# Attention and two expert layers on one core: one activation table set, a slot inversion in fp32r, and four PSUM banks for a first transpose

## The chip, the cores and the metric

The kernel runs on one core of a Trainium2 chip. The metric is the device time of one execution in microseconds (us). Three timed executions of the kernel before took 674.22, 668.58 and 673.66 us, so their median is 673.66 us.

## The reference, cut to what matters

The program chains a decaying linear attention and two mixture-of-experts layers over the same 1536 rows of 512 numbers.

```
x = attention(q, k, v, lam)                    # 2 batches, 8 heads, 768 positions
# first layer: one expert per row
logits = norm(x) @ norm(emb).T / tau           # 1536 x 8
e = argmax(logits); gate = softmax(logits)[e]
x = gate * (relu(x @ w1[e]) @ w2[e])           # w1 512x1024, w2 1024x512, 8 experts
# second layer: two experts per row
noisy = x @ w_gate + log1p(exp(x @ w_noise)) * noise
top2 = two best of noisy; g = softmax(noisy[top2])
out = sum over the two: g_k * (relu(x @ w1b[e_k]) @ w2b[e_k])
```

Everything is float32. The kernel keeps that accuracy in its large matrix products by splitting each factor into an fp32r part and a remainder, and adding three products.

## The kernel before, in words

The code is written by hand: every engine has its own instruction list, and semaphores order them. Nothing is planned by a scheduler, so an instruction waits for its own semaphores and for all that stands ahead of it on its engine. In time the program has five stages: the attention (to about 80 us), the routing of the first layer, its expert loop, a middle stage that reads x back and routes the second layer, and the second expert loop.

**Routing.** VectorE finds each row's expert, and two matrix products (`count`, L788 and L789) count the rows. `route(s)` (s is 0 for the first layer, 1 for the second) then gives each of the 128 x 12 rows (24 tiles of 128 for two experts a row) a slot: a chunk of 224 (s = 0) or 416 (s = 1) rows that share an expert, cut into 2 or 4 row tiles of 112 or 104 rows. The slots must be inverted: for each place in each tile, which row goes there. That is done by matrix products of one-hots (`invert`, L799). For each of the NT = 12 or 24 row groups, VectorE makes a one-hot of the place within the tile (`at_row`, L1117, one instruction per group, bf16, 112 or 104 columns). One instruction for all groups makes the one-hot of the tile (`at_tile`, L1109, 28 or 60 columns per group), and two more multiply it by the row id's low part (`lane`, L1112) and high part (`first_of`, L1113), since bf16 can't hold a whole id. TensorE loads `at_row[t]` as weights and streams the two halves of `id_at_tile[t]`: two products per group, 24 or 48 in all, summed in one bank. PE takes the groups by threes, on the semaphore `row_spread`. VectorE casts the sum to `source` (L1121), GpSimd uses it to gather rows of x from DRAM into `xrow` (L377), and TensorE runs three `keep_warm` products (L932) meanwhile.

**The turn of a chunk.** Each row tile of x, gathered, is transposed by TensorE (`turn_x`, L810, four transposes) into one PSUM bank (`xt_ps`, bank 3). ScalarE rounds it into `xTh` (`x_split_hi`, L555), and VectorE subtracts to get `xTl` (`x_split_lo`, L1165). Since there is one bank, `turn_x` waits on `x_lo` for the tile before it. The first product of the first layer (L834) waits for the last tile's `x_lo`. In the loops, the next chunk's tiles are turned between products of the second layer; only a stage's first chunk (g = 0) has nothing beside it.

**The expert loops.** L834 to L836 are the three products of the first matrix, L853 to L855 (s = 0) and L873 to L875 (s = 1) those of the second. ScalarE and VectorE apply relu, split the result and split the weights of the next expert (L571, L1026).

**The middle stage.** Twelve tiles of x are read back and transposed (`turn_x2`, L912), copied by ScalarE (`keep_x2`, L658), and multiplied by the gate weights (`score_gates`, L920) by groups of four tiles. For each of the three groups ScalarE runs `soften` (L668): Abs, Exp and Ln one after the other. Its order is: eight tiles kept, then alternately four more kept with `soften(0)` ahead of them, `soften(1)`, `soften(2)`, and an Exp (L676). VectorE's loop over the groups is `keep_logits2(i)`, `scale_logits(i)` (L1250, L1251; it gives `soften(i)` its input), and then, for the group before, `add_noise(i-1)` (L1258 to L1261, after `soften(i-1)`), `best` (L1050) and `best_at` (L1055). After the last group `route(1)` follows.

**Activation tables.** ScalarE evaluates Sqrt, Exp and Ln from a table set in force. No line of the kernel before loads one: loads are put in by the compiler where the next function needs another set. Copy, Square, Abs and Relu lie in every set used here. ScalarE's order after the attention is: Sqrt of the norms (L544), two casts of weights (L547), and an Exp that waits for `gate_in` (L549).

Of the kernel before, what the change touches and what calls it, by code (L numbers as in the profile page):

```python
# [16 lines left out]
ALU = mybir.AluOpType  # L17
# [3 lines left out]
F32R = mybir.dt.float32r  # L21
BF16 = mybir.dt.bfloat16
# [3 lines left out]
P = 128  # L26
# [3 lines left out]
def moe_pipeline(nc, q_in, lam, emb, tau, gates, noise, w1, w2, out):  # L30

    TT = q_in.shape[0]
# [5 lines left out]
    KD = D // P  # L38
# [20 lines left out]
    with ctx:  # L59
        def sb(name, shape, dt=F32, at=ctx):  # L60
            return at.enter_context(nc.sbuf_tensor(name, shape, dt))

        def sem(name):
            return ctx.enter_context(nc.semaphore(name))
# [15 lines left out]
        ranker = sb("ranker", [P, P], F32R)  # L80
        iota = sb("iota", [P, P])
        iota_e = iota[:, 0:E]
        row_iota = [sb(f"row_iota{s}", [P, P], BF16) for s in range(2)]
        far = [sb(f"far{s}", [P, E]) for s in range(2)]
        lane = sb("lane", [P, 1])
        first_of = sb("first_of", [P, 2 * TT], BF16)
        scan_on = [sb(f"scan_on{s}", [P, E, k * TT]) for s, k in enumerate(TOPK)]
        zeros = sb("zeros", [P, D])

# [66 lines left out]
        am = [sb(f"am{b}", [P, 2, HP, P], at=att) for b in range(2)]  # L156
        att.close()
        inv = ExitStack()
        at_tile = sb("at_tile", [P, 2 * TT, COLS[1]], BF16, at=inv)
        id_at_tile = sb("id_at_tile", [P, 2 * TT, 2, COLS[1]], BF16, at=inv)  # L160
        at_row = sb("at_row", [P, 2 * TT, P], BF16, at=inv)
        inv.close()
        mid = ExitStack()
        x2T = sb("x2T", [P, 8, KD, P], at=mid)
# [23 lines left out]
        pool_passed = sem("pool_passed")  # L188
        rooted, chosen, counted, routed = sem("rooted"), sem("chosen"), sem("counted"), sem("routed")
        gate_in, gate_exp = sem("gate_in"), sem("gate_exp")  # L190
        id_spread, row_spread, inverted, source_kept = (sem(n) for n in ("id_spread", "row_spread", "inverted", "source_kept"))
        picked, out_picked = ([sem(f"{n}{s}") for s in range(2)] for n in ("picked", "out_picked"))
        gate_picked, target_kept = sem("gate_picked"), sem("target_kept")
        yrow_free = [sem(f"yrow_free{r}") for r in range(RT[0])]
# [37 lines left out]

        scores_ps = [[banks[2 * b + i] for i in range(2)] for b in range(2)]
        out_ps, upd_ps, turn_ps, lg_ps = banks[4], banks[5], banks[6], banks[7]
        h_ps, xt_ps, y_ps, yrow_ps = banks[0:3], banks[3], banks[4:6], banks[6:8]
        rank_ps, count_ps, inv_ps, lg2_ps = banks[6], banks[7], banks[5], banks[5]

        def w1_at(lo, k, j):
# [112 lines left out]
        def _(pool):  # L351
# [6 lines left out]
            nc.gpsimd.iota(lane[:, :], pattern=[[0, 1]], base=1, channel_multiplier=1,  # L358
                           allow_small_or_imprecise_dtypes=True)
            nc.gpsimd.iota(first_of[:, :], pattern=[[0, 2], [P, TT // 2], [P * TT // 2, 2]], base=0, channel_multiplier=0,  # L360
                           allow_small_or_imprecise_dtypes=True)
            pool.wait_ge(pool_step, 2)
            nc.gpsimd.affine_select(out=ident[:, :], in_=ident[:, :], compare_op=ALU.not_equal, fill=1.0, base=0,
# [138 lines left out]
        def _(act):  # L502
# [39 lines left out]
                    nc.scalar.copy(piece(c)[0], raw[c]).then_inc(rounded[0], 1)  # L542
            act.wait_ge(x_sq, TT)
            nc.scalar.activation(norm[:, 0, :], ssq[:, :], ACT.Sqrt).then_inc(rooted, 1)  # L544
            for c in LATE:
                act.wait_ge(raw_in[0][c], 16)
                nc.scalar.copy(piece(c)[0], raw[c]).then_inc(rounded[0], 1)  # L547
# [3 lines left out]
            def x_split_hi(s, g, r):  # L551

                n = TR[s]
                act.wait_ge(x_turned[s], g * RT[s] + (r + 1))
                nc.scalar.copy(xTh[:, :, r * n:(r + 1) * n],  # L555
                               xt_ps[:, 0:KD * n].rearrange("p (k t) -> p k t", k=KD)).then_inc(x_hi[s], 1)

            def relu_hi(s, g, j):

# [120 lines left out]
        def _(pe):  # L680
# [110 lines left out]
            def invert(s):  # L791

                n = TOPK[s] * TT
                pe.wait_ge(id_spread, s + 1)
                for t in range(n):
                    if t % 3 == 0:
                        pe.wait_ge(row_spread, TT // 3 * s + t // 3 + 1)
                    for c in range(2):
                        last = pe.matmul(inv_ps[0:TR[s], 0:COLS[s]], at_row[:, t, 0:TR[s]], id_at_tile[:, t, c, 0:COLS[s]],  # L799
                                         start=(t == 0 and c == 0), stop=(t == n - 1 and c == 1))  # L800
                last.then_inc(inverted, 1)

            def turn_x(s, g, r):

                n = TR[s]
                pe.wait_ge(x_in[s][r], g * 16 + 16)
                if not (type(g) is int and g * RT[s] + r == 0):
                    pe.wait_ge(x_lo[s], g * RT[s] + r)
                for k in range(KD):
                    last = pe.transpose(xt_ps[:, k * n:(k + 1) * n], xrow[r][0:n, k * P:(k + 1) * P], ident[0:n, 0:n])  # L810
                last.then_inc(x_turned[s], 1)

            def turn_y(g, r):
# [140 lines left out]
        def _(dve):  # L954
            steps = [0]

            def step(ins):

                steps[0] += 1
                ins.then_inc(dve_step, 1)  # L960
                dve.wait_ge(dve_step, steps[0])
# [6 lines left out]
            n = 1  # L968
# [96 lines left out]
            def route(s):  # L1065
# [12 lines left out]
                def flat(t):  # L1078
# [25 lines left out]

                step(nc.vector.tensor_scalar(col_f[:, 0, 0:NT], slot_f[:, 0:NT], 1.0 / T, float(3 << 22), ALU.mult, ALU.add))
                step(nc.vector.tensor_scalar(col_f[:, 1, 0:NT], col_f[:, 0, 0:NT], -float(3 << 22), None, ALU.add))
                nc.vector.scalar_tensor_tensor(out=row_f[:, 0:NT], in0=col_f[:, 1, 0:NT], scalar=-float(T),
                                               in1=slot_f[:, 0:NT], op0=ALU.mult, op1=ALU.add)
                step(nc.vector.tensor_tensor(out=at_tile[:, 0:NT, 0:G], in1=iota[:, 0:G].unsqueeze(1).to_broadcast([P, NT, G]),  # L1109
                                             in0=col_f[:, 1, 0:NT].unsqueeze(2).to_broadcast([P, NT, G]),  # L1110
                                             op=ALU.is_equal))
                nc.vector.tensor_scalar(id_at_tile[:, 0:NT, 0, 0:G], at_tile[:, 0:NT, 0:G], lane[:, 0:1], None, ALU.mult)  # L1112
                nc.vector.tensor_tensor(out=id_at_tile[:, 0:NT, 1, 0:G], in0=at_tile[:, 0:NT, 0:G],  # L1113
                                        in1=first_of[:, 0:NT].unsqueeze(2).to_broadcast([P, NT, G]),
                                        op=ALU.mult).then_inc(id_spread, 1)
                for t in range(NT):
                    last = nc.vector.tensor_scalar(at_row[:, t, 0:T], row_iota[s][:, 0:T], row_f[:, t:t + 1], None, ALU.is_equal)  # L1117
                    if t % 3 == 2:
                        last.then_inc(row_spread, 1)
                dve.wait_ge(inverted, s + 1)  # L1120
# [39 lines left out]
            def x_split_lo(s, g, r):  # L1160

                n = TR[s]
                part = slice(r * n, (r + 1) * n)
                dve.wait_ge(x_hi[s], g * RT[s] + (r + 1))
                nc.vector.tensor_tensor(out=xTl[:, :, part], in0=xt_ps[:, 0:KD * n].rearrange("p (k t) -> p k t", k=KD),  # L1165
                                        in1=xTh[:, :, part], op=ALU.subtract).then_inc(x_lo[s], 1)

            def relu_lo(s, g, j):
# [180 lines left out]
```

## Time and profile before

| | |
|---|---|
| median of three timed runs | 673.66 us |
| profiled execution, its time | 676.59 us |
| its span, first to last instruction | 674.8 us |
| mean granted TensorE clock (1.0 is full) | 0.95 |
| busy: TensorE products / VectorE / ScalarE / GpSimd | 598.3 / 354.6 / 261.3 / 192.1 us |
| chain of work that ended last | TensorE 84%, DMA 5%, VectorE 5%, ScalarE 2%, issue 2% |

The profiled execution is 1.79 us longer than its span, and 2.9 us longer than the median run. A busy time is a sum over the whole span, so it does not tell which stage waits for what; the chain and the timeline of a stage do. An engine that stands idle off the chain costs nothing.

### The profile page before, as it was taken

The numbers are of one execution on the slowest core, as the hardware profiler recorded it, in microseconds if no ns is written. First come the engines' busy times: TensorE is split into PE (matmuls) and PEld (weight loads), VectorE is DVE, ScalarE is ACT, GpSimd is POOL, SyncE is SP. The second block draws the span as 40 slices with busy tenths as digits, with TensorE's granted clock in tenths as the row PEclk, the third lists the DMA queues.
The fourth block names the chain that finished last, engine by engine and source line by source line (L and its number), as shares of the span: only waits on it lengthen the run. The fifth ranks groups of instructions, "written<-read, shape, count | busy, mean of one in ns | idle before, by whom it ended". The sixth has DMA issues, their size and how long they took to land.

```text
span 674.8 us, 11447 instructions
## 1 busy us (share of the span) xinstructions
PE 598.3 (89%) x4033; PEld 549.0 (81%) x4033; DVE 354.6 (53%) x670; ACT 261.3 (39%) x423; POOL 192.1 (28%) x220
## 2 busy tenths in 40 slices
PE   2699747999999999975469999999999999999993
PEld 2588527889888988843359999999999999999992
DVE  3588571576667666733823255453635536263511
ACT  2244601355445544538013334343433434343320
POOL 2000011211221221020054227254362735443252
PEclk9999957999999999978579999999999999999998
DMA  6967831796776677574041537455583745642111
GB/s 196 353 231 258 271 149 57 240 327 213 240 242 207 213 240 225 178 268 155 1 104 48 176 110 212 129 168 165 146 251 113 207 127 161 171 146 71 49 50 49
DMA packets 40667, 116.72 MB, mean 173 GB/s; under 512 B 10403, under 2 KB 11427, under 8 KB 39069
## 3 DMA queue, kind: packets, MB, share of 16 engines
q1 hardware_dynamic: 27222, 89.51, 41.5%
q0 software_dynamic: 11264, 26.25, 13.0%
q10 hardware_dynamic: 2154, 0.60, 0.4%
q8 instruction: 17, 0.28, 0.2%
q14 instruction: 10, 0.08, 0.0%
HBM read 100.78 MB, written 17.12 MB: 175 GB/s over the span
## 4 chain that ended last, share of the span: by engine, by line
PE 84%; DMA 5%; DVE 5%; ACT 2%; issue 2%; POOL 0%; SPq 0%; POOLq 0%; DVEq 0%; ACTq 0%
PE bank L834 12%; PE bank L835 12%; PE bank L836 12%; PE bank L873 7%; PE bank L874 7%; PE bank L875 7%; PE bank L855 4%; PE bank L854 4%; PE bank L853 4%; PE bank L810 3%; PE bank L710 2%; PE bank L820 2%; PE bank L703 2%; PE bank L690 2%; DMA mask<-pow_d 1%
## 5 line engine op out<-in xcount | busy, mean ns | idle before, releaser
L834 PE MATMUL bank<-xTh,W 128*128 128x224 f32 (+1 forms) x512 | 164.4, 321 | 2.5 <-DVE xTl L1165 2.5
L835 PE MATMUL bank<-xTl,W 128*128 128x224 f32 (+1 forms) x512 | 161.7, 316 | 0.0
L836 PE MATMUL bank<-xTh,W 128*128 128x224 f32 (+1 forms) x512 | 161.7, 316 | 0.0
L1171 DVE SCALAR_TENSOR_TENSOR hTl<-bank,hTh 128x224 fp32r<-128x224 f32 (+1 forms) x128 | 62.8, 491 | 138.1 <-ACT hTh L561 137.4
L561 ACT ACTIVATE hTh<-bank 128x224 fp32r<-128x224 f32 (+1 forms) x128 | 56.1, 438 | 165.8 <-PE bank L836 164.8
L834 PEld LDWEIGHTS bank<-xTh,W 128*128 128x128 f32 x512 | 99.1, 194 | 3.7 <-DVE xTl L1165 3.0
L835 PEld LDWEIGHTS bank<-xTl,W 128*128 128x128 f32 x512 | 99.2, 194 | 0.6
L836 PEld LDWEIGHTS bank<-xTh,W 128*128 128x128 f32 x512 | 98.9, 193 | 0.2
L873 PE MATMUL bank<-hTh,W 128*128 128x416 f32 x256 | 92.1, 360 | 0.0
L874 PE MATMUL bank<-hTl,W 128*128 128x416 f32 x256 | 89.8, 351 | 0.0
L875 PE MATMUL bank<-hTh,W 128*128 128x416 f32 x256 | 89.7, 350 | 0.0
L1026 DVE TENSOR_TENSOR W<-x_all,W 128x1024 fp32r<-128x1024 f32 x64 | 78.0, 1223 | 21.5 <-ACT W L571 20.5
L1026 DVE TENSOR_TENSOR W<-raw,W 128x1024 fp32r<-128x1024 f32 x64 | 76.9, 1223 | 9.8 <-ACT W L571 9.8
L571 ACT CAST W<-x_all 128x1024 fp32r<-128x1024 f32 x60 | 62.2, 1042 | 6.0 <-PE bank L855 6.0
L418 POOL DMA_INDIRECT out_dram<-yrow,picked_target x32 | 33.0, 1033 | 103.6 <-DVE yrow L1185 85.8
L571 ACT CAST W<-raw 128x1024 fp32r<-128x1024 f32 x60 | 61.5, 1054 | 0.0
L377 POOL DMA_INDIRECT xrow<-x_d,picked_ids x36 | 35.2, 977 | 92.3 <-DVE yrow L1178 63.9
L1165 DVE TENSOR_TENSOR xTl<-bank,xTh 128x416 fp32r<-128x416 f32 (+1 forms) x48 | 28.9, 603 | 61.5 <-ACT xTh L555 61.5
L555 ACT CAST xTh<-bank 128x416 fp32r<-128x416 f32 (+1 forms) x48 | 24.9, 518 | 82.6 <-PE bank L810 82.6
L377 POOL DMA_INDIRECT xrow<-x_d,source x12 | 11.9, 990 | 141.4 <-DVE source L1121 133.3
L853 PE MATMUL bank<-W,hTh 128*112 128x512 f32 x128 | 51.2, 400 | 0.0
L855 PE MATMUL bank<-W,hTl 128*112 128x512 f32 x128 | 50.3, 393 | 0.0
(165 smaller groups left out, 829.4 us busy)
## 6 DMA issues: line engine op xcount, KB each, us to landing
raw<-moe_w_dram SPq DMA_DIRECT2D x64, 512.0 KB, 6.3
x_all<-moe_w_dram SPq DMA_DIRECT2D x64, 512.0 KB, 4.4
qkv<-att_in_dram SPq DMA_DIRECT2D x12, 1024.0 KB, 6.8
x_d<-x_all SPq DMA_DIRECT2D x12, 256.0 KB, 7.5
out_dram<-zeros SPq DMA_DIRECT2D x1, 3072.0 KB, 13.5
x_all<-x_d SPq DMA_DIRECT2D x12, 256.0 KB, 6.1
xrow<-x_d,picked_ids POOLq DMA_INDIRECT x36, 5.8
gate_row<-gates_d,picked_gate POOLq DMA_INDIRECT x32, 3.7
```

The source lines that it names most:

```text
L561: nc.scalar.activation(hTh[:, j, 0:NC[s]], h_ps[j % 3][:, 0:NC[s]], ACT.Relu).then_inc(h_hi[s], 1)
L571: nc.scalar.copy(piece(c)[0], raw[c]).then_inc(rounded[s], 1)
L834: pe.matmul(h, w1_at(0, k, j), xTh[:, k, 0:n], start=(k == 0), stop=False)
L835: pe.matmul(h, w1_at(0, k, j), xTl[:, k, 0:n], start=False, stop=False)
L836: last = pe.matmul(h, w1_at(1, k, j), xTh[:, k, 0:n], start=False, stop=(k == KD - 1))
L853: pe.matmul(y, hTh[:, k, rows], w2_rows(0, k), start=(k == 0), stop=False)
L855: last = pe.matmul(y, hTl[:, k, rows], w2_rows(0, k), start=False, stop=(k == KF - 1))
L873: pe.matmul(y, w2_cols(0, k, d), hTh[:, k, 0:n], start=(k == 0), stop=False)
L874: pe.matmul(y, w2_cols(0, k, d), hTl[:, k, 0:n], start=False, stop=False)
L875: last = pe.matmul(y, w2_cols(1, k, d), hTh[:, k, 0:n], start=False, stop=(k == KF - 1))
L1026: nc.vector.tensor_tensor(out=lo, in0=raw[c], in1=hi, op=ALU.subtract).then_inc(piece_split[s], 1)
L1171: nc.vector.scalar_tensor_tensor(out=hTl[:, j, 0:NC[s]], in0=h_ps[j % 3][:, 0:NC[s]], scalar=0.0, in1=hTh[:, j, 0:NC[s]], op0=ALU.max, op1 ...
```

## The change

Three edits that do not depend on each other:

1. After the Sqrt, ScalarE loads one table set by its name, which holds exp and ln.
2. The inversion no longer splits the id. `ids` (f32) holds whole row ids; for each group VectorE makes a one-hot row of the place times the id (`id_at_row`, one instruction with two per-partition scalars, fp32r), and `at_tile` becomes fp32r and is used as it is. PE runs one product per group instead of two, with `id_at_row[t]` as weights. The computation of `row_f` now has a wait behind it (`step`), and `at_tile` none.
3. `xt_ps` becomes a function: the tiles of a stage's first chunk go to banks 3, 4, 6 and 7, one each, without a wait on `x_lo`; all other chunks use bank 3 as before.

```diff
-        row_iota = [sb(f"row_iota{s}", [P, P], BF16) for s in range(2)]
+        row_iota = [sb(f"row_iota{s}", [P, P]) for s in range(2)]
-        lane = sb("lane", [P, 1])
-        first_of = sb("first_of", [P, 2 * TT], BF16)
+        ids = sb("ids", [P, 2 * TT])
...
-        at_tile = sb("at_tile", [P, 2 * TT, COLS[1]], BF16, at=inv)
-        id_at_tile = sb("id_at_tile", [P, 2 * TT, 2, COLS[1]], BF16, at=inv)
-        at_row = sb("at_row", [P, 2 * TT, P], BF16, at=inv)
+        at_tile = sb("at_tile", [P, 2 * TT, COLS[1]], F32R, at=inv)
+        id_at_row = sb("id_at_row", [P, 2 * TT, P], F32R, at=inv)
...
+        XT_FIRST = (3, 4, 6, 7)
+        def xt_ps(g, r):
+            return banks[XT_FIRST[r] if type(g) is int and g == 0 else 3]
...
-            nc.gpsimd.iota(lane[:, :], pattern=[[0, 1]], base=1, channel_multiplier=1,
-            nc.gpsimd.iota(first_of[:, :], pattern=[[0, 2], [P, TT // 2], [P * TT // 2, 2]], base=0, channel_multiplier=0,
+            nc.gpsimd.iota(ids[:, :], pattern=[[0, 2], [P, TT // 2], [P * TT // 2, 2]], base=1, channel_multiplier=1,
...
             nc.scalar.activation(norm[:, 0, :], ssq[:, :], ACT.Sqrt).then_inc(rooted, 1)
+            nc.scalar.preload_act_table_set("natural_log_exp_and_others")
             for c in LATE:
...
-                    for c in range(2):
-                        last = pe.matmul(inv_ps[0:TR[s], 0:COLS[s]], at_row[:, t, 0:TR[s]], id_at_tile[:, t, c, 0:COLS[s]],
-                                         start=(t == 0 and c == 0), stop=(t == n - 1 and c == 1))
+                    last = pe.matmul(inv_ps[0:TR[s], 0:COLS[s]], id_at_row[:, t, 0:TR[s]], at_tile[:, t, 0:COLS[s]],
+                                     start=(t == 0), stop=(t == n - 1))
...
-                if not (type(g) is int and g * RT[s] + r == 0):
+                if not (type(g) is int and g == 0):
                     pe.wait_ge(x_lo[s], g * RT[s] + r)
...
-                nc.vector.scalar_tensor_tensor(out=row_f[:, 0:NT], in0=col_f[:, 1, 0:NT], scalar=-float(T),
-                                               in1=slot_f[:, 0:NT], op0=ALU.mult, op1=ALU.add)
-                step(nc.vector.tensor_tensor(out=at_tile[:, 0:NT, 0:G], in1=iota[:, 0:G].unsqueeze(1).to_broadcast([P, NT, G]),
+                step(nc.vector.scalar_tensor_tensor(out=row_f[:, 0:NT], in0=col_f[:, 1, 0:NT], scalar=-float(T),
+                                                    in1=slot_f[:, 0:NT], op0=ALU.mult, op1=ALU.add))
+                nc.vector.tensor_tensor(out=at_tile[:, 0:NT, 0:G], in1=iota[:, 0:G].unsqueeze(1).to_broadcast([P, NT, G]),
                                              in0=col_f[:, 1, 0:NT].unsqueeze(2).to_broadcast([P, NT, G]),
-                                             op=ALU.is_equal))
-                nc.vector.tensor_scalar(id_at_tile[:, 0:NT, 0, 0:G], at_tile[:, 0:NT, 0:G], lane[:, 0:1], None, ALU.mult)
-                nc.vector.tensor_tensor(out=id_at_tile[:, 0:NT, 1, 0:G], in0=at_tile[:, 0:NT, 0:G],
-                                        in1=first_of[:, 0:NT].unsqueeze(2).to_broadcast([P, NT, G]),
-                                        op=ALU.mult).then_inc(id_spread, 1)
+                                             op=ALU.is_equal).then_inc(tile_spread, 1)
                 for t in range(NT):
-                    last = nc.vector.tensor_scalar(at_row[:, t, 0:T], row_iota[s][:, 0:T], row_f[:, t:t + 1], None, ALU.is_equal)
+                    last = nc.vector.tensor_scalar(id_at_row[:, t, 0:T], row_iota[s][:, 0:T], row_f[:, t:t + 1], ids[:, t:t + 1],
+                                                   ALU.is_equal, ALU.mult)
```

## Rows read from the trace of the kernel before

**Rows 1.** The page's second part: granted TensorE clock in 40 slices of the span.

```profile
PEclk9999957999999999978579999999999999999998
```

**Rows 2.** Busy time by stretch: length, PE, PEld, DVE, ACT, POOL, clock, DMA share, GB/s.

```profile
106.00:289.00 183.00, 182.50 (x1208) 160.52 (x1209) 115.81 (x155) 86.87 (x138) 36.37 (x42) 0.98 0.67 220
347.00:665.00 318.00, 316.32 (x1776) 310.61 (x1776) 141.65 (x180) 114.35 (x180) 133.98 (x140) 0.99 0.47 134
```

**Rows 3.** Timeline, middle stage: start, length, engine, line, operation, idle before it.

```profile
308.63 1.28 ACT L668 ACT_TABLE_LOAD   x1
310.77 1.12 PE L912 MATMUL bank<-ident,x_all 128*128 128x128 f32 x8 [0.51 <-ACT x2T L658]
312.66 1.28 ACT L668 ACT_TABLE_LOAD   x1
314.60 0.18 DVE L1251 TENSOR_TENSOR logits<-bank,gate 128x32 f32<-128x32 f32 x1
315.75 0.19 DVE L1258 SCALAR_TENSOR_TENSOR soft<-shifted,soft 128x32 f32<-128x32 f32 x1 [0.97 <-ACT soft L668]
317.32 0.16 DVE L1055 FIND_INDEX8 mi<-mx,logits 128x8 uint32<-128x8 f32 x1
319.01 0.19 DVE L1258 SCALAR_TENSOR_TENSOR soft<-shifted,soft 128x32 f32<-128x32 f32 x1 [1.53 <-issue]
```

**Rows 4.** Groups by line: count, busy us, mean ns of one, idle before and its releaser.

```profile
L668 ACT ACT_TABLE_LOAD x5 | 6.4, 1283 | 0.1
L668 ACT ACTIVATE soft<-soft 128x32 f32<-128x32 f32 x6 | 1.4, 229 | 0.1
```

**Rows 5.** Timeline, ScalarE's Exp behind the attention.

```profile
85.84 0.28 ACT L549 ACTIVATE shifted<-shifted 128x96 f32<-128x96 f32 x1 [1.06 <-DVE shifted L1149]
```

**Rows 6.** Timeline, the inversions of the first and the second layer.

```profile
93.47 1.99 DVE L1117 TENSOR_SCALAR at_row<-row_iota,row_f 128x112 bf16<-128x112 bf16 x12
94.18 2.39 PE L799 MATMUL bank<-id_at_tile,at_row 128*112 128x28 bf16 x24 [5.51 <-DVE at_row L1117]
326.87 1.65 DVE L1109 TENSOR_TENSOR at_tile<-col_f,iota 128x1440 bf16<-128x1440 f32 x1
330.64 3.84 DVE L1117 TENSOR_SCALAR at_row<-row_iota,row_f 128x104 bf16<-128x104 bf16 x24
331.34 4.34 PE L799 MATMUL bank<-id_at_tile,at_row 128*104 128x60 bf16 x48 [9.04 <-DVE at_row L1117]
```

**Rows 7.** VectorE, f32 with one per-partition scalar: timeline of four, and a group.

```profile
35.65 1.12 DVE L1004 SCALAR_TENSOR_TENSOR state<-state,qpow,bank 128x128 f32<-128x128 f32 x4
L1016 DVE TENSOR_SCALAR emb_s<-emb_s,emb_n 8x512 f32<-8x512 f32 x1 | 0.5, 473 | 0.0
```

**Rows 8.** TensorE, fp32r products: a stretch at half clock, and a lone one.

```profile
106.50:110.00 3.50, 3.50 (x16) 3.50 (x17) 0.17 (x1) 0.36 (x1) 0.36 (x2) 0.50 0.23 70
L788 PE MATMUL bank<-oh,ranker 128*128 128x96 f32 (+1 forms) x2 | 1.0, 488 | 14.0 <-DVE oh L1073 14.0
```

**Rows 9.** Timeline, turns of the first chunks; last, gathers of 330 to 350 us.

```profile
104.61 0.60 PE L810 MATMUL bank<-ident,xrow 112*128 112x112 f32 x4 [2.20 <-DMA xrow<-x_d,source]
340.20 0.98 POOL L377 DMA_INDIRECT xrow<-x_d,source  x1 [0.31 <-issue]
341.69 0.55 PE L810 MATMUL bank<-ident,xrow 104*128 104x104 f32 x4 [1.31 <-DVE xTl L1165]
343.55 0.55 PE L810 MATMUL bank<-ident,xrow 104*128 104x104 f32 x4 [1.31 <-DVE xTl L1165]
347.55 0.71 PE L834 MATMUL bank<-xTh,W 128*128 128x416 f32 x1 [1.22 <-DVE xTl L1165]
DMA to landing us min/median/max: 3.5/3.6/3.9
```

**Rows 10.** Busy time by stretch, where the clock rises behind each first product.

```profile
112.00:112.50 0.50, 0.50 (x5) 0.50 (x5) 0.11 (x1) 0.35 (x1) 0.00 (x0) 0.70 0.00 0
351.00:351.50 0.50, 0.50 (x4) 0.48 (x3) 0.00 (x0) 0.00 (x0) 0.12 (x1) 0.77 0.00 0
```

More of the change, by code:

```diff
@@ L190, in moe_pipeline @@
         gate_in, gate_exp = sem("gate_in"), sem("gate_exp")
-        id_spread, row_spread, inverted, source_kept = (sem(n) for n in ("id_spread", "row_spread", "inverted", "source_kept"))
+        tile_spread, row_spread, inverted, source_kept = (sem(n) for n in ("tile_spread", "row_spread", "inverted", "source_kept"))
         picked, out_picked = ([sem(f"{n}{s}") for s in range(2)] for n in ("picked", "out_picked"))
@@ L234, in moe_pipeline @@
         out_ps, upd_ps, turn_ps, lg_ps = banks[4], banks[5], banks[6], banks[7]
-        h_ps, xt_ps, y_ps, yrow_ps = banks[0:3], banks[3], banks[4:6], banks[6:8]
+        h_ps, y_ps, yrow_ps = banks[0:3], banks[4:6], banks[6:8]
+        XT_FIRST = (3, 4, 6, 7)
+        def xt_ps(g, r):
+            return banks[XT_FIRST[r] if type(g) is int and g == 0 else 3]
         rank_ps, count_ps, inv_ps, lg2_ps = banks[6], banks[7], banks[5], banks[5]
@@ L357, in _ @@
                            allow_small_or_imprecise_dtypes=True)
-            nc.gpsimd.iota(lane[:, :], pattern=[[0, 1]], base=1, channel_multiplier=1,
-                           allow_small_or_imprecise_dtypes=True)
-            nc.gpsimd.iota(first_of[:, :], pattern=[[0, 2], [P, TT // 2], [P * TT // 2, 2]], base=0, channel_multiplier=0,
+            nc.gpsimd.iota(ids[:, :], pattern=[[0, 2], [P, TT // 2], [P * TT // 2, 2]], base=1, channel_multiplier=1,
                            allow_small_or_imprecise_dtypes=True)
@@ L555, in x_split_hi @@
                 nc.scalar.copy(xTh[:, :, r * n:(r + 1) * n],
-                               xt_ps[:, 0:KD * n].rearrange("p (k t) -> p k t", k=KD)).then_inc(x_hi[s], 1)
+                               xt_ps(g, r)[:, 0:KD * n].rearrange("p (k t) -> p k t", k=KD)).then_inc(x_hi[s], 1)
             def relu_hi(s, g, j):
@@ L793, in invert @@
                 n = TOPK[s] * TT
-                pe.wait_ge(id_spread, s + 1)
+                pe.wait_ge(tile_spread, s + 1)
                 for t in range(n):
@@ L806, in turn_x @@
                 pe.wait_ge(x_in[s][r], g * 16 + 16)
-                if not (type(g) is int and g * RT[s] + r == 0):
+                if not (type(g) is int and g == 0):
                     pe.wait_ge(x_lo[s], g * RT[s] + r)
                 for k in range(KD):
-                    last = pe.transpose(xt_ps[:, k * n:(k + 1) * n], xrow[r][0:n, k * P:(k + 1) * P], ident[0:n, 0:n])
+                    last = pe.transpose(xt_ps(g, r)[:, k * n:(k + 1) * n], xrow[r][0:n, k * P:(k + 1) * P], ident[0:n, 0:n])
                 last.then_inc(x_turned[s], 1)
@@ L1164, in x_split_lo @@
                 dve.wait_ge(x_hi[s], g * RT[s] + (r + 1))
-                nc.vector.tensor_tensor(out=xTl[:, :, part], in0=xt_ps[:, 0:KD * n].rearrange("p (k t) -> p k t", k=KD),
+                nc.vector.tensor_tensor(out=xTl[:, :, part], in0=xt_ps(g, r)[:, 0:KD * n].rearrange("p (k t) -> p k t", k=KD),
                                         in1=xTh[:, :, part], op=ALU.subtract).then_inc(x_lo[s], 1)
```

## The prediction

> **What bounds the kernel now.** I read the page's clock line first, because it shows where the program leaves its steady state: TensorE has its full clock in all slices but two groups, slices 6 and 7 and slices 18 to 21 [rows 1]. Then the busy time by stretch: in the two expert loops TensorE is busy 182.50 of 183 and 316.32 of 318 us [rows 2]. Nothing in this change touches a product of the loops, so they keep their length, and a microsecond saved ahead of a loop is a microsecond off the end. Only the two gaps count: the routing of the first layer (85 to 106 us) and the middle stage (289 to 347 us). There I read the timeline, asking of each instruction what it waited for.
>
> **The change part by part.**
>
> *The table set.* ScalarE loads a table five times among the `soften` lines, at 1.28 us each, while an activation takes 0.23 [rows 4]. A load in the path is not yet a gain: VectorE comes next, and it has an order of its own.
> First, the load at 308.63 kept tiles 9 and 10 of x waiting, and TensorE waited 0.51 us for them at 310.77 [rows 3]. Without it that wait goes, but TensorE then waits on the turn ahead of it, so I count 0.4 us. `scale_logits(2)`, whose last instruction runs from 314.60 to 314.78, comes at about 314.4 instead.
> Second, `add_noise(1)` began at 315.75 after 0.97 us of waiting for ScalarE, which was loading tables [rows 3]. Without loads `soften(1)` is done by about 312.9 (three activations at 0.23 and their gaps behind the last kept tile), so VectorE goes on at 314.4.
> Third, from `add_noise(1)` to the end of its index search took 315.75 to 317.48, with the next instruction able to start some 0.15 before that: 1.55 us. `soften(2)` gets its input at 314.3 and needs 0.75, so it is done at 315.1, before VectorE wants it. `add_noise(2)`, the head of the rest of the path, starts at 314.4 + 1.55 = 315.95 instead of 319.01 [rows 3]: **-3.1 us**. Upper end -3.3 (if the whole 0.51 is saved); lower end -1.7, if only the third wait goes and `add_noise(1)` stays at 315.75. VectorE is the limit after this.
> The load that moves goes ahead of two casts; the Exp behind them had 1.06 us of idle time, and it needs a load now as well, right ahead of it [rows 5]. The same 1.28 us is spent in either order, so the Exp costs nothing; the two casts come 1.28 us later, and the subtraction that uses them stands on VectorE behind the whole routing. Without that cover it would cost 1.28.
>
> *The inversion, second layer.* At present `at_tile` starts at 326.87, the one-hot rows at 330.64, and TensorE works from 331.34 to 335.68 [rows 6]. Between 326.87 and 330.64 lie `at_tile` (1.65) and two multiplies. The multiplies go, a wait of about 0.1 joins ahead of `at_tile`; rows start at about 328.6, 2.05 earlier.
> But each of the 24 row instructions changes from bf16 with one scalar to f32 with two. No row shows that. Lower end 0.16 a piece, the present pitch (3.84 / 24) [rows 6]: there is more data and one more operand, so not less. Upper end 0.32, twice that. Nearest is an f32 instruction with one scalar and a second tensor on 128 columns: four in 1.12 with 0.34 for the last, 0.26 from start to start [rows 7]; `at_tile` shows 1.65 us for 1440 columns, 1.15 ns each [rows 6], so 24 columns fewer are 0.03 less. I take 0.24, the value of the nearest row. VectorE is then done at 328.6 + 24 x 0.24 = 334.4, and TensorE still has the last three products: at half clock an fp32r product takes 3.50 / 16 = 0.22 [rows 8], so 0.65 and 0.1 of latency. The end is 335.15, against 335.68: **-0.5 us**.
> VectorE paces it now, where TensorE did. At 0.16 TensorE paces: from 329.2, 24 x 0.22 = 5.3 gives 334.5, -1.2 us. At 0.32 it ends at 337.0, +1.3.
> A rule speaks against this edit. VectorE's f32 tensor_scalar with one scalar took 473 ns for 512 columns, 0.92 ns each with all its fixed time in it [rows 7], so it is faster by the column than `at_tile`. The Trainium skill, VectorE: DVE Perf Modes, section "The perf-mode tier table", gives tensor_scalar four columns a cycle in bf16 and two in f32; the row agrees with a rate above one. By the page's 0.96 GHz, 104 columns would take an estimated 27 ns more than in bf16, 0.19 a piece, and the term would be -1.2 with TensorE pacing. On a second scalar the rule is silent.
>
> *The inversion, first layer.* Half as many rows, and what is removed is smaller (336 one-hot columns, not 1440; about a quarter of 2.05, 0.5). Rows start at 93.47 - 0.5 = 92.97, are done at 92.97 + 12 x 0.24 = 95.85, the end is 96.6; it is 96.57 now [rows 6]. **0**. By the same ends -0.5 and +1.0.
>
> *Four banks.* In the second layer's first chunk the turns follow each other at 343.55 - 341.69 = 1.86 us, each held 1.31 by `xTl` of the tile before [rows 9]. With four banks each waits for its own gather. GpSimd issues the fourth at 340.20; landing takes 3.6, so it is there at 343.8. Turn, round and subtract take one period, 1.86: TensorE's first product comes at 345.65 instead of 347.55 [rows 9]: **-1.9 us**. By the landing's 3.5 and 3.9, -2.0 and -1.6. The gathers become the bound. GpSimd's queue: the second chunk's gathers wait for the turns and so come up to 2 us earlier, but behind the fourth gather in any case, so they can't hold it. ScalarE's gate store, and GpSimd's reads behind it, move ahead with the last turn. In the first layer the second tile waited for its gather, 2.20 us, not for a bank [rows 9]: 0.
>
> *At nothing:* one iota instead of two on GpSimd in the first microseconds, and f32 instead of bf16 output of two preparations on VectorE (of the order of 0.05).
>
> **The sum**: -3.1 - 0.5 + 0 - 1.9 = -5.5 us. The profiled execution (676.59) would become 671.1; it lies 2.9 above the median of the runs, and I set the same saving against that median: 673.66 - 5.5 = **668.2 us**.
>
> **The clock** is the largest thing left out. The first product of the first layer starts at 106.5, that of the second at 347.55, both at 0.50 (1.2 GHz), and the full 2.4 GHz returns at about 112.2 (0.70 over 112.0 to 112.5) and 351.2 (0.77 over 351.0 to 351.5) [rows 8 to 10]: 5.7 and 3.7 us at half rate, which cost 2.8 and 1.8. The change brings the second first product closer to the warm-up products. That may keep the clock up (to -1.8), or the cold stretch may be as long there as in the first layer (+1.0). Which it is seems to differ with the instant, so I count 0.
>
> **The rivals.**
> *Cheap rows and a kept clock.* The second scalar is loaded beside the first (-1.2 and -0.5 for the inversions) and, or, the clock stays up in the second layer (-1.8). Both: -3.1 - 1.7 - 1.9 - 1.8 = -8.5, 665.2 us; one alone, 666.4 to 667.0. For it: the same f32 row, and the turns come closer together. Against: nothing shows two scalars, and the clock fell before with turns running. Chance 0.33.
> *VectorE takes it back.* Rows at 0.32: +1.3 and +1.0 in the inversions, so -2.7, 671.0 us. Against: the f32 row of 512 columns at 0.92 ns each [rows 7]. Chance 0.12.
> *The tables come back.* The named load is added, and the compiler goes on placing its own. The middle stage is as before, only inversion and turns gain: -2.4, 671.3 us. The profile can't tell. The Trainium skill, ScalarE activation tables: per-element evaluation and per-set limits, section "Table sets in the compiler and the runtime", says that the back end places loads per block by the longest run and, at ties, takes the highest-index set; no row here shows how a load by name fares with it. Chance 0.05.
> *Slower: fp32r weights aren't hidden.* If each one-hot product with few streamed columns costs what the lone one does, 0.49 [rows 8], instead of 0.22 in a stream, 36 of them take 17.6 us. From starts at 329.2 and 93.6 (three rows behind the first) the inversions end at 341.0 and 99.5, +5.3 and +2.9; with -3.1 and -1.9 that is +3.2, 676.9 us. It decides from 0.40 a product. Against: in the stream at half clock loads and products overlap in full. Chance 0.05.
> The forecast itself: 0.45.
>
> **How the numbers follow.** What a measurement of this kernel can tell from no change is about 1%, 6.7 us; the three runs alone span 5.6. The forecast, VectorE and tables cases lie within 1%; the first rival is beyond it with most of its chance when both halves hold, and about half when one does, and the forecast's upper part with the clock's luck reaches it too: faster 0.38. Slower by over 1% needs the last rival and more: 0.03. Within: 0.59. The range runs from 663.5 (the first rival with the spread of runs) to 672.5 (VectorE and tables cases, with some spread); left out are the last rival and the tails.
>
> **What would show it.** No table load between the named one and the end; `add_noise(2)` about 3 us earlier relative to the read of x2, without waiting for ScalarE. The start-to-start time of the 24 row instructions: 0.24, and TensorE waiting between groups of three; 0.16 to 0.19 means TensorE paces, 0.3 that the edit loses. The fourth turn right behind its gather, and some 9.9 us from the end of the inversion to the first product, now 11.9. Granted clock at that product: 0.50 by the forecast. I am wrong if the loops change length, or if the gathers, now issued as early, land later.

## The result and the profile after

The changed kernel takes 668.65 us, the median of 20 runs, beside 673.79 us for the kernel before, also 20 runs. The ratio is 0.992 with a 95% interval of 0.9907 to 0.9934: 5.4 us less by the ratio (4.4 to 6.3), 5.1 by the medians. The forecast was 668.2 and 5.5 less.

The profiled execution of after took 667.51 us (span 665.7), that of before 676.59, so the two profiles lie 9.1 us apart, more than the medians. Where the rest comes from is shown at the end of this section; the terms are therefore compared stage by stage and not by the two spans.

**The clock.** The page's clock line of after, to be held against [rows 1]. The two groups of low slices are still there.

```profile
PEclk9999958999999999998579999999999999999998
```

**The tables.** After, the groups with a table load in them (count, busy us, mean ns of one, idle before):

```profile
L509 ACT ACT_TABLE_LOAD x1 | 1.3, 1283 | 7.3 <-DVE powz L972 7.3
L516 ACT ACT_TABLE_LOAD x1 | 1.3, 1283 | 0.0
L547 ACT ACT_TABLE_LOAD x1 | 1.3, 1283 | 0.0
L671 ACT ACTIVATE soft<-soft 128x32 f32<-128x32 f32 x6 | 1.4, 229 | 0.2
```

The five loads of `soften` [rows 4] are gone, and so is a sixth that stood behind them (ahead of the Exp of L676); the one ahead of the Exp behind the attention has become the named load, L547, and nothing is loaded after it. Its place in ScalarE's timeline, beside [rows 5]:

```profile
81.24 0.21 ACT L546 ACTIVATE norm<-ssq 128x12 f32<-128x12 f32 x1
81.47 1.28 ACT L547 ACT_TABLE_LOAD   x1
82.76 1.99 ACT L550 CAST W<-x_all 128x1024 fp32r<-128x1024 f32 x2
85.69 0.28 ACT L552 ACTIVATE shifted<-shifted 128x96 f32<-128x96 f32 x1 [0.94 <-DVE shifted L1148]
```

The Exp still waits 0.94 us for VectorE (1.06 before), so the load cost nothing there. In the middle stage VectorE's timeline of after answers to [rows 3]:

```profile
308.59 0.18 DVE L1250 TENSOR_TENSOR logits<-bank,gate 128x32 f32<-128x32 f32 x1
308.69 0.18 DVE L1257 SCALAR_TENSOR_TENSOR soft<-shifted,soft 128x32 f32<-128x32 f32 x1
308.90 0.19 DVE L1259 TENSOR_TENSOR soft<-soft,noise_s 128x32 f32<-128x32 f32 x1
...
310.44 0.19 DVE L1257 SCALAR_TENSOR_TENSOR soft<-shifted,soft 128x32 f32<-128x32 f32 x1
```

The first row is `scale_logits(2)`, the second `add_noise(1)`, the last `add_noise(2)`. Both additions of noise now follow without a wait; before they waited 0.97 us (for ScalarE) and 1.53 us. From `scale_logits(2)` to `add_noise(2)` it is 1.85 us, where it was 4.41.

**The inversion.** Timeline of after, second layer, beside [rows 6]:

```profile
318.42 1.66 DVE L1111 TENSOR_TENSOR at_tile<-col_f,iota 128x1440 fp32r<-128x1440 f32 x1
319.99 5.93 DVE L1115 TENSOR_SCALAR id_at_row<-row_iota,row_f,ids 128x104 fp32r<-128x104 f32 x24
320.95 5.75 PE L801 MATMUL bank<-at_tile,id_at_row 128*104 128x60 f32 x24 [7.22 <-DVE id_at_row L1115]
```

The rows begin 1.57 us behind `at_tile` instead of 3.77, and take 5.93 us instead of 3.84. The busy time over 320 to 326 us (length, PE, PEld, DVE, ...) has VectorE busy for 5.92 of 6.00 us, without a gap.

```profile
320.00:326.00 6.00, 5.03 (x22) 4.19 (x22) 5.92 (x25) 0.00 (x0) 0.00 (x0) 0.50 0.00 0
```

TensorE's 5.03 us doesn't tell whether it waits: from its first product, at 320.95, only 5.05 us of the window are left, and the records of its products overlap. The starts of single products in the trace tell it. Within a group of three they follow each other by 0.16 to 0.20 us, and the next group comes 0.36 us (the first time 0.30) behind the last of them. So from the second group on the groups start 0.72 to 0.74 us apart, which is three rows of VectorE. TensorE waits for VectorE between groups.

**The turns.** Timeline of after beside [rows 9]: the third and the fourth gather, the four turns in two pairs, the first product; last, the line on the landing of the gathers.

```profile
329.93 0.98 POOL L379 DMA_INDIRECT xrow<-x_d,source  x1 [0.30 <-issue]
331.22 0.98 POOL L379 DMA_INDIRECT xrow<-x_d,source  x1 [0.31 <-issue]
331.74 1.18 PE L812 MATMUL bank<-ident,xrow 104*128 104x104 f32 x8
335.30 1.65 PE L812 MATMUL bank<-ident,xrow 104*128 104x104 f32 x8 [2.38 <-DMA xrow<-x_d,source]
338.17 0.71 PE L836 MATMUL bank<-xTh,W 128*128 128x416 f32 x1 [1.22 <-DVE xTl L1164]
...
DMA to landing us min/median/max: 3.5/3.7/5.3
```

No turn waits for `xTl` any more: the wait now names a gather. But it is the third one, which took 5.3 us to land instead of 3.6, and behind it the last two turns run together at half clock, eight transposes in 1.65 us. The cast to `source` stood at 326.74, so 11.43 us pass to the first product, not the 9.9 of the forecast.

**Why the two profiles differ by more.** The stretch in which x is read back and turned for the gates, busy time and clock (seventh figure) over 295 to 300 us, after first, before second:

```profile
295.00:300.00 5.00, 4.05 (x52) 2.90 (x52) 0.00 (x0) 2.93 (x5) 0.00 (x0) 1.00 1.04 353
```

```profile
295.00:300.00 5.00, 2.26 (x10) 1.82 (x11) 0.00 (x0) 1.17 (x2) 1.41 (x4) 0.66 0.78 261
```

After, the clock was full there; before, it had fallen to half by the end of the stretch. From the end of the first layer's last product to the start of `scale_logits(2)` it took 21.4 us after and 25.4 before. Among the profiles of the experiments below this stretch takes anything from 21.8 to 24.7 us, whichever parts of the change they hold, so most of these 4.0 us belongs to the one execution that was profiled and not to the change.

### The profile page after: what moved, and what is told of

Read it like the earlier page. It is cut to its first block, busy times and chain, and to the rows that moved or that the text cites. A ratio compares the mean times of both kernels' runs of the same rounds, so it can differ in the third digit from the quotient of the medians.

```text
span 665.7 us, 11360 instructions
## 1 busy us (share of the span) xinstructions
PE 597.1 (90%) x3997; PEld 546.7 (82%) x3997; DVE 354.9 (53%) x666; ACT 254.1 (38%) x417; POOL 195.1 (29%) x219
## 4 chain that ended last, share of the span: by engine, by line
PE 85%; DMA 5%; DVE 4%; issue 2%; ACT 2%; POOL 1%; SPq 0%; POOLq 0%; DVEq 0%
PE bank L836 12%; PE bank L838 12%; PE bank L837 12%; PE bank L875 7%; PE bank L877 7%; PE bank L876 7%; PE bank L857 4%; PE bank L856 4%; PE bank L855 4%; PE bank L812 3%; PE bank L713 2%; PE bank L822 2%; PE bank L706 2%; PE bank L693 2%; DMA xrow<-x_d,source 1%
## 5 line engine op out<-in xcount | busy, mean ns | idle before, releaser
L379 POOL DMA_INDIRECT xrow<-x_d,source x12 | 11.9, 990 | 133.9 <-DVE source L1120 126.4
```

## The experiments

A time without interval is the median of its runs; savings are taken from the ratios, times 673.7 us. The theory is the prediction's: three terms that add, tables -3.1, banks -1.9, inversion -0.5, with the clock about as before.

**e1: the named load alone, on the kernel before.**

```diff
             nc.scalar.activation(norm[:, 0, :], ssq[:, :], ACT.Sqrt).then_inc(rooted, 1)
+            nc.scalar.preload_act_table_set("natural_log_exp_and_others")
```

> The kernel before with the named table load alone. If the saving is VectorE's order behind ScalarE (my theory): -2.5 to -3.1 us against the kernel before; from the end of scale_logits(2) to add_noise(2) about 1.8 us instead of 4.2 to 4.5, with VectorE never waiting for ScalarE there; no load behind the named one. If the middle stage was really held by the read of x2 and the clock (rival), the stretch shortens but the time moves by less than 1 us.

670.18 us, ratio 0.9956 (0.9936 to 0.9975): -3.0 us (-1.7 to -4.3). One line holds more than half of the gain. Its profile has the same shape as after: `add_noise(2)` starts 1.85 us behind `scale_logits(2)`.

```profile
311.19 0.18 DVE L1252 TENSOR_TENSOR logits<-bank,gate 128x32 f32<-128x32 f32 x1
313.04 0.19 DVE L1259 SCALAR_TENSOR_TENSOR soft<-shifted,soft 128x32 f32<-128x32 f32 x1
```

**e2: the fp32r inversion alone, on the kernel before.**

```diff
-                nc.vector.tensor_scalar(id_at_tile[:, 0:NT, 0, 0:G], at_tile[:, 0:NT, 0:G], lane[:, 0:1], None, ALU.mult)
...
-                    last = nc.vector.tensor_scalar(at_row[:, t, 0:T], row_iota[s][:, 0:T], row_f[:, t:t + 1], None, ALU.is_equal)
+                    last = nc.vector.tensor_scalar(id_at_row[:, t, 0:T], row_iota[s][:, 0:T], row_f[:, t:t + 1], ids[:, t:t + 1],
+                                                   ALU.is_equal, ALU.mult)
```

> The kernel before with the fp32r inversion alone. My theory: VectorE paces at 0.24 us a row, so the first layer's inversion ends +0.1 and the second's -0.4 us against the kernel before, counted from the scan of the counts: -0.3 us in all, no difference that can be measured. Rival (fewer products free TensorE, and the products before were the bound): -1.2 us or better.

674.24 us, ratio 1.0001 (0.9981 to 1.0021): no difference that can be told, which is what a term of a few tenths looks like. In its profile the time from the scan of the counts to the cast to `source` is 0.1 us longer in the first layer and 0.4 us shorter in the second, as expected.

**e3: the four banks alone, on the kernel before.**

```diff
+        XT_FIRST = (3, 4, 6, 7)
+        def xt_ps(g, r):
+            return banks[XT_FIRST[r] if type(g) is int and g == 0 else 3]
...
-                if not (type(g) is int and g * RT[s] + r == 0):
+                if not (type(g) is int and g == 0):
                     pe.wait_ge(x_lo[s], g * RT[s] + r)
```

> The kernel before with four banks for a stage's first chunk alone. My theory as forecast: -1.9 us, with the fourth gather landing 3.6 us after its issue and the first product of the second layer 9.9 to 10.1 us behind the end of the inversion (11.9 before). Rival, from the one profile of the changed kernel (11.5 us, third gather landing 5.3 us after its issue): gathers land late once the turns no longer hold them back, and the gain is 0.4 us.

671.93 us, ratio 0.9983 (0.9961 to 1.0004): -1.1 us (-2.6 to +0.3). Its first chunk, timeline of TensorE's turns:

```profile
337.61 1.18 PE L816 MATMUL bank<-ident,xrow 104*128 104x104 f32 x8
...
339.57 0.57 PE L816 MATMUL bank<-ident,xrow 104*128 104x104 f32 x4 [0.78 <-DMA xrow<-x_d,source]
...
341.03 0.96 PE L816 MATMUL bank<-ident,xrow 104*128 104x104 f32 x4 [0.89 <-DMA xrow<-x_d,source]
...
343.21 0.71 PE L840 MATMUL bank<-xTh,W 128*128 128x416 f32 x1 [1.22 <-DVE xTl L1171]
```

The third and fourth turn wait for their gathers, as forecast. The last turn takes 0.96 us instead of 0.57, because the clock fell (to 0.50, at 340.9) while TensorE waited, so the first product comes 10.51 us behind the cast. The four gathers of this chunk landed 3.6 to 3.8 us after their issue, so the rival's late gathers don't show here. The timed effect, 1.1 us, lies between the full term of 1.9 and the rival's 0.4; by itself it doesn't differ from nothing.

**e4: after, with the second chunk's gathers held back.** The third gather of after landed late, and with four banks the second chunk's gathers are issued earlier. The rival: they share the queue and delay it. Here GpSimd waits for all four turns before it issues any of them.

```diff
+            pool.wait_ge(x_turned[1], RT[1])
             for r in range(RT[1]):
-                pool.wait_ge(x_turned[1], r + 1)
                 fetch_x(1, r, source[1][:, RT[1]:2 * RT[1]])
```

> The changed kernel, but the second layer's second-chunk gathers wait until all four tiles of the first chunk are turned. If the late third gather (5.3 us) of the changed kernel came from the second chunk's gathers running beside it: all four land in 3.5 to 3.9 us, the first product comes 9.9 us behind the end of the inversion, and the time falls by 1 to 1.5 us against the changed kernel (to about 667.3). If late landings are chance: no difference, 668.5, and some profile shows a landing over 4.5 us all the same.

668.81 us, ratio 0.9923 (0.9896 to 0.9949), that of after. The third gather and the turn behind it in its timeline:

```profile
331.35 0.98 POOL L379 DMA_INDIRECT xrow<-x_d,source  x1 [0.31 <-issue]
336.55 0.93 PE L812 MATMUL bank<-ident,xrow 104*128 104x104 f32 x8 [2.28 <-DMA xrow<-x_d,source]
```

It lands 5.2 us after its issue with no gather of the second chunk out. The rival falls; the cause of late landings is not that.

The traces show what stands beside it. The third gather lands late (5.3, 5.2 and 4.7 us) in after, e4 and e5 (below), the three profiles with the whole change and no filler products on TensorE (e6, below). In exactly these three of all twelve, a packet of another DMA queue, of the kind `instruction` (16 KB, 0.9 to 1.4 us long), starts between that gather's issue and its landing. The queues (packets, MB, share of 16 engines) of after over 329.93 to 335.25 us:

```profile
q0 software_dynamic: 318, 0.84, 57.4%
q8 instruction: 1, 0.02, 1.0%
```

Where that packet falls differs between versions of the code: in the six profiles with the old inversion it comes 2.0 to 2.6 us ahead of the cast to `source`, in e6 and e9 within 0.5 us of it, in after, e4 and e5 5.1 to 6.0 us behind it, and in e2 13.4 us behind it. In the other nine profiles the first chunk's four gathers landed within 3.9 us. The two go together in every profile, but that is not an experiment: no run moved the packet on purpose, and in e2 one ran beside a gather of the second chunk that landed in 3.8 us.

**e5: what one row instruction costs.** Forty instructions on VectorE are added in the attention, in five groups of eight: 104 columns in bf16 with one scalar, bf16 with two, f32 to fp32r with one, with two, and with one scalar and an immediate.

```diff
+            for i in range(8):
+                last = nc.vector.tensor_scalar(p_out[1][:, i, :], p_row[:, 0:104], ids[:, i:i + 1], ids[:, i + 8:i + 9], ALU.is_equal, ALU.mult)
```

> The changed kernel with 40 more VectorE instructions of 104 columns behind the first preparations, eight each of: bf16 with one per-partition scalar; bf16 with two; f32 to fp32r with one; f32 to fp32r with two; f32 to fp32r with one and an immediate. My theory: the row went from 0.16 to 0.24 us by two parts, the second scalar (about 0.06) and the halved rate of f32 (about 0.03): 0.16, 0.22, 0.19, 0.24, 0.19. Rival (the second scalar is free and f32 or fp32r loses its doubled rate): 0.16, 0.16, 0.24, 0.24, 0.24. Only the start-to-start times count; the kernel is some us longer by the added work.

The timeline gives the length of eight (second figure), in the order above:

```profile
17.08 1.34 DVE L1026 TENSOR_SCALAR p_out<-p_row,ids 128x104 bf16<-128x104 bf16 x8
18.46 1.83 DVE L1029 TENSOR_SCALAR p_out<-p_row,ids 128x104 bf16<-128x104 bf16 x8
20.32 1.56 DVE L1032 TENSOR_SCALAR p_out<-p_row,ids 128x104 fp32r<-128x104 f32 x8
21.91 2.04 DVE L1035 TENSOR_SCALAR p_out<-p_row,ids 128x104 fp32r<-128x104 f32 x8
23.99 1.56 DVE L1038 TENSOR_SCALAR p_out<-p_row,ids 128x104 fp32r<-128x104 f32 x8
```

Less the duration of one (246, 306, 270, 328 and 269 ns by the groups), and by the seven steps between starts, the pitches are 0.156, 0.218, 0.184, 0.245 and 0.184 us. A second per-partition scalar costs 0.06 us, an immediate in its place nothing, f32 for bf16 0.028. The whole inversion's pitch is the sum: 0.156 + 0.06 + 0.03 = 0.245, and after shows (5.93 - 0.32) / 23 = 0.244.

**e6: after, with TensorE kept busy between the turns.** The clock was the largest term left out of the prediction. If it falls because TensorE waits for gathers, products that nobody needs, put into those waits, hold it.

```diff
                     turn_x(s, 0, r)
+                    for _ in range(((2, 2), (0, 1, 1, 2))[s][r]):
+                        pe.matmul(banks[0][:, :], ident[:, :], zeros[:, :], start=True, stop=True)
```

> The changed kernel with TensorE products on a matrix of zeros between the turns of both first chunks (two behind each tile of the first layer; none, one, one and two behind those of the second), into a bank that nothing reads, so that TensorE does not stand idle ahead of the first products. Theory: the half-clock stretch behind each first product (3.4 us and 3.8 to 6.3 us in the profiles) is what idle TensorE costs there; if the clock holds, -1.7 to -4 us against the changed kernel, 665 to 667. Rival: products on zeros or so few of them don't hold it, and they delay the turns: 668.5 to 670, with 0.50 behind the first products.

664.29 us, ratio 0.9865 (0.9835 to 0.9895): by the ratios 3.7 us less than after. Its windows behind the two first products (clock seventh figure):

```profile
105.00:117.00 12.00, 12.00 (x102) 11.52 (x101) 3.10 (x9) 3.10 (x9) 0.50 (x3) 1.00 0.07 20
336.00:348.00 12.00, 12.00 (x61) 11.21 (x61) 2.96 (x5) 2.16 (x5) 5.42 (x8) 1.00 0.30 71
```

and those of after. In the first layer its stream begins at full clock (105.62) and falls to 0.50 at 106.4; in the second the clock is 0.50 as the stream begins:

```profile
106.00:109.00 3.00, 3.00 (x18) 3.00 (x18) 0.39 (x1) 0.36 (x1) 0.37 (x2) 0.57 0.27 82
338.00:341.00 3.00, 2.83 (x8) 2.72 (x9) 0.11 (x1) 0.00 (x0) 0.83 (x1) 0.50 0.76 155
341.00:343.00 2.00, 2.00 (x10) 1.94 (x10) 0.01 (x1) 0.52 (x1) 0.00 (x0) 0.77 0.10 10
```

The clock stays at 1.00, which is 2.4 GHz, through both starts. After spent 3.4 and 3.8 us at half rate behind them, worth half of that, 3.6 us. The stretch from the cast to the first product falls from 11.43 to 9.87 us too; here the first chunk's four gathers landed in 3.4 to 3.7 us. Together that would be 5.2 us for this pair of profiles, more than the 3.7 timed; after's 11.43 is the longest of the profiles with four banks.

**e7: tables and banks together, the old inversion.** It is after with the inversion of before (the edit of e2 undone).

> The named load and the four banks on the kernel before, with its old inversion. If the inversion is worth -0.3 us, as its own run and the profiles say: no difference from the changed kernel, about 668.8 us. If it does save more once the turns no longer follow it one by one (rival): 1 us or more above the changed kernel, 669.7 or higher.

668.71 us, ratio 0.9927 (0.9905 to 0.9948), against 668.65 of after: the inversion is worth nothing that can be told, this time by leaving it out.

**e8: the filler alone, on the kernel before.** The two added lines are those of e6.

> The kernel before with the same filler products between the turns. If idle TensorE ahead of the first products is the cause of the half-clock stretches, they shorten here as well: -1.5 to -4 us, 670 to 672; the turns stay a serial chain of 1.86 to 2.24 us each, so the four banks are worth less where the clock holds (rival to my account of their gain). If the filler doesn't hold the clock, 673.8 or a little above.

670.71 us, ratio 0.9956 (0.9935 to 0.9977): -3.0 us, as much as the tables give, with a clock of 1.00 at both first products. The one bank still sets the turns: the chain of `xTl` is 1.86 us a tile, at full clock.

```profile
336.07 0.55 PE L810 MATMUL bank<-ident,xrow 104*128 104x104 f32 x4 [1.31 <-DVE xTl L1167]
...
337.93 0.55 PE L810 MATMUL bank<-ident,xrow 104*128 104x104 f32 x4 [0.43 <-DVE xTl L1167]
...
339.79 0.55 PE L810 MATMUL bank<-ident,xrow 104*128 104x104 f32 x4 [0.43 <-DVE xTl L1167]
...
341.55 0.71 PE L834 MATMUL bank<-xTh,W 128*128 128x416 f32 x1
```

**e9: e6, with more warm-up products ahead of the read of x.** The middle stretch took 21.4 to 25.4 us in the profiles; nine products instead of six may hold it.

```diff
             stage(0)
-            keep_warm(6)
+            keep_warm(9)
             pe.wait_ge(misc_in, 64)
```

> The changed kernel with the filler between the first chunks' turns, and nine instead of six warm-up products ahead of the read of x2: they take 8.0 us at full clock, and TensorE stood idle from 5.3 to 8.0 or 8.4 us behind their start. The profiles so far take 21.4 to 25.4 us from the last product of the first layer to the end of scale_logits(2), the longer ones with TensorE at half clock in the turns of x2. Theory: that spread is the same idle TensorE; the stretch falls to 21 to 22 us and the time by 1 to 2 us against the filler version (662.5 to 663.5). Rival: the spread is the read of x2 from DRAM; 664.3, no difference, and the stretch stays above 23 in the profile.

663.7 us, ratio 0.9853 (0.9825 to 0.9881), beside e6's 0.9865: the intervals cover each other. The windows of 295 to 300 us (e9 first, then e6) show the clock held in its profile and lost in the other:

```profile
295.00:300.00 5.00, 4.14 (x53) 3.02 (x53) 0.58 (x3) 2.65 (x6) 0.00 (x0) 1.00 1.00 326
```

```profile
295.00:300.00 5.00, 4.85 (x43) 3.74 (x45) 0.00 (x0) 2.59 (x5) 0.00 (x0) 0.50 1.03 387
```

The stretch itself is 22.0 us in e9 and 23.4 in e6, as the theory has it. But after had 1.00 there with six, and 21.4 us, so one profile proves little, and the times don't tell the two apart. Inconclusive. It is the fastest version that ran, and like e6 it beats both kernels.

**e10: banks and filler, on the kernel before.** With the clock held, what are the banks worth?

> The kernel before with the four banks and the filler, no table load and the old inversion. If the banks are worth what the forecast said once the clock holds: 9.9 to 10.2 us from the cast of the inversion to the first product, where the filler alone showed 11.4, so -1.2 to -1.5 us against the filler alone, about 669.3. If the gathers land late often enough to eat it (rival): 670.5, no difference from the filler alone.

667.7 us, ratio 0.991 (0.9884 to 0.9936), beside 0.9956 for e8: about 3 us less, with intervals that just meet. From the cast to the first product it is 10.05 us instead of e8's 11.38, the 1.3 expected of that stretch. The two profiles lie 1.9 us apart, of which another 0.5 is in the middle stretch. The timed difference is larger, and the rest isn't explained.

## Why the prediction was right, by its own steps

The lengths below are differences of starts in the profiles. "Cast" is VectorE's cast to `source`.

| stretch | one bank, no filler | one bank and filler | four banks, no filler | four banks and filler |
|---|---|---|---|---|
| cast to first product, second layer (us) | before 11.83, e1 12.80, e2 13.24 | e8 11.38 | e3 10.51, after 11.43, e4 10.68, e5 10.21, e7 10.16 | e6 9.87, e9 9.80, e10 10.05 |

| stretch | old | new |
|---|---|---|
| `scale_logits(1)` to `scale_logits(2)` | 4.20 (before), 4.35 to 4.36 (e2, e3, e8, e10) | 3.80 (after, e1, e4, e6, e7, e9) |
| `scale_logits(2)` to route(1)'s scan | 7.74 (before, e2, e3, e8, e10) | 5.18 (after, e1) |
| scan to cast, second layer | 13.35 to 13.38 (before, e1, e3, e7, e8) | 12.96 to 12.98 (after, e2, e4, e6) |
| scan to cast, first layer | 7.90 | 8.02 |

**Tables, -3.1 forecast.** Shown, term by term: 0.40 against before's own profile (0.56 against the other four with the old tables) ahead of `scale_logits(2)`, where I counted 0.4; 2.56 behind it, where I counted 2.7; together -2.96 to -3.12, and -3.0 timed in e1. The 1.55 us that I took from `add_noise(1)` to `add_noise(2)` is 1.75 in after; `add_noise(1)` starts before `scale_logits(2)` has ended, which gives back some of that. That VectorE's order is the limit then is seen in its timeline, where nothing waits for ScalarE. The Exp after the attention had its cover, and the moved load cost nothing. The rival in which the compiler's loads come back fell: none came back.

**Inversion, second layer, -0.5, first layer, 0.** Measured -0.4 and +0.12. The step on which it hung was the pitch of a row, 0.24, taken from another f32 instruction; e5 and after give 0.244 to 0.245. That it came out so well is in part luck: the row it was taken from has a second tensor and not a second scalar, and e5 shows the parts of the sum. So VectorE paces, as forecast, and the cheap-rows half of the first rival (0.16 to 0.19) and the dear rows of the second (0.32) both fell. The weighed rule held for what it speaks of: f32 for bf16 costs 0.028 us a row, where the Trainium skill, VectorE: DVE Perf Modes, section "The perf-mode tier table", led to an estimated 27 ns. What it is silent on, the second scalar, costs twice that, and it is what eats the edit. Products with fp32r weights were hidden: TensorE waited between groups, and the slower rival fell. The 0.22 us that I took for such a product was that of 224 streamed columns; with 60 they start 0.16 to 0.20 us apart within a group, at half clock.

**Four banks, -1.9.** The mechanism is shown: the turns wait for gathers and not for `xTl`. The size is right on average: the three one-bank profiles without filler have a mean of 12.62 us from cast to first product, the five with four banks 10.60. But neither number is the forecast's. 11.9 was a good case of before: its first turn came 4.1 us behind the cast, where e1 and e2 had 4.7 and 5.0, because the warm-up products ahead of it ran longer at half clock, and one more of their turns ran at half clock (2.24 us to the next instead of 1.86). And 9.9 is reached only with the filler. What I left out is the clock, which falls in these waits, and in the whole change the third gather, which landed late in after, e4 and e5. My last condition, that the gathers might "land later", has come true there, but not for the banks alone: in e3 and e7, and in the three profiles with four banks and filler, the first chunk's gathers landed within 3.9 us, as in before. Timed alone, the banks gave 1.1 us with zero inside the interval; on top of the tables (e7 beside e1) 2.0, with 2.0 of uncertainty; with the clock held (e10 beside e8) about 3. That they are worth 1.9 is consistent with all runs and proven by none.

**The clock, counted 0.** Right for the change. In the second layer after begins its stream at 0.50, as forecast, and the half-rate time behind the first product is 3.8 us against 3.6 before; over all profiles without filler it is 3.7 to 5.7 with one bank and 3.4 to 6.2 with four, with means of 4.9 and 4.6. In the first layer it is 3.4 against 5.8, but e1 to e4, with different edits, show 3.4 and e7 6.4, so the 5.8 belongs to the profile and not to an edit. "A kept clock", the other half of the first rival, didn't happen by itself. I had priced the half-rate time of before at 2.8 and 1.8, together 4.6: e8 got 3.0 (1.5 to 4.4) with the filler, e6 3.7 on top of after. The loops, which I said would keep their length, do so but for this: from the first product to the end of the last, the first one took 182.7 us before, 181.6 after, and 180.1 in the profiles with filler; from its first product to the end of the span, the second took 327.3, 327.6 and 326.0 to 326.1 us.

**The sum.** -5.5 forecast, -5.4 by the ratio. The parts timed alone (e1, e2, e3) make -3.0 + 0.1 - 1.1 = -4.0, with some 2.4 us of uncertainty in the sum (1.3, 1.4 and 1.45 added as squares); e7 with two of them makes -4.9. Nothing timed calls for an interaction. The profiles hint at one: with four banks and no filler, the stretch from cast to first product has a mean of 10.8 us with the new inversion (after, e4, e5, with the late third gather) and 10.3 with the old one (e3, e7), which would eat the inversion's 0.4; so few profiles don't show it.

**Open:** whether the instruction packet beside it is what makes the third gather land 1 to 2 us late in the whole change, since no run moved it; why e10 gains more over e8 than its stretch shows; and what decides from one execution to the next whether the clock falls while x is read back, which moves the middle stage by up to 4 us.

## What to carry to other kernels

Price an instruction in a paced loop by its operands too, with a few copies of it in an idle place of the kernel: a product saved on TensorE was paid back here by a second scalar on VectorE. A load or a wait taken away is worth only the way to the next engine's own order, and that can be read ahead in the timeline (3.1 forecast, 3.0 measured). Where TensorE waits in short pieces ahead of a long stream of products, fill the waits with products that nobody reads: two lines were worth as much as this whole change's best part.

## What was not expected of the hardware

VectorE's second per-partition scalar costs 0.06 us an instruction at 104 columns, in bf16 and in f32, where an immediate costs nothing (0.245 against 0.184). A table load keeps ScalarE for 1.28 us and no longer: the cast behind the named one starts at 82.76, 0.01 us after it ends. The Trainium skill, ScalarE: Activation LUTs, section "What ACT_TABLE_LOAD costs", counts a drain of about 1.38 us on top; no drain shows in this place. And the landing of a gather of 104 rows is not a constant: 3.5 to 5.3 us in the same few microseconds of one profile, the late one with an instruction packet beside it (e4).
